# Head 1's clusters behind the first scores, and a reordered centroid prologue, in a blocked attention kernel

**Profiler page.** One profiled execution on the slowest core, in us unless ns is written; L12 is line 12 of the kernel. 1 busy time (PEld: TensorE's weight loads), 2 busy tenths in 40 slices (PEclk: granted clock), 3 DMA queues, 4 the chain that ended last, 5 costly groups with the idle time before them and its releaser, 6 DMA issues. The chain is left out here.

```text
span 724.3 us, 12862 instructions
## 1 busy us (share of the span) xinstructions
PE 639.8 (88%) x4596; PEld 575.3 (79%) x4596; DVE 443.0 (61%) x784; ACT 404.5 (56%) x767; POOL 293.3 (40%) x277
## 2 busy tenths in 40 slices
PE   2899999999999999689999998834998999999993
PEld 1798989898999999468888887724887989888883
DVE  5479898988889897074664654362653336555620
ACT  3388888888888898155446455112553335445520
POOL 3247676767776874652430100003133030431221
PEclk9999999999999999799999999965999999999998
DMA  4745455545555330521210000008566255665310
GB/s 122 211 110 138 112 152 138 152 121 144 132 154 143 89 88 3 184 108 59 73 44 29 14 15 30 14 15 305 165 230 211 88 175 179 231 216 199 118 34 13
DMA packets 37380, 86.11 MB, mean 119 GB/s; under 512 B 6719, under 2 KB 8895, under 8 KB 37314
## 3 DMA queue, kind: packets, MB, share of 16 engines
q1 hardware_dynamic: 33474, 75.78, 35.6%
q0 software_dynamic: 3840, 9.45, 3.9%
HBM read 53.74 MB, written 12.58 MB: 92 GB/s over the span
## 5 line engine op out<-in xcount | busy, mean ns | idle before, releaser
L448 DVE TENSOR_TENSOR p_lo<-t_ps,p_hi 128x384 f16<-128x384 f32 x192 | 104.0, 548 | 17.3 <-ACT p_hi L328 17.2
L328 ACT ACTIVATE p_hi<-t_ps 128x384 f16<-128x384 f32 x192 | 91.4, 488 | 40.6 <-PE t_ps L558 40.1
L443 DVE TENSOR_REDUCE neg_max<-s_ps 128x1 f32<-128x768 f32 x96 | 91.6, 954 | 20.0 <-PE s_ps L547 19.2
L558 PE MATMUL t_ps<-consts,p_exp 128*128 128x128 f32 x576 | 94.5, 280 | 8.8 <-DVE p_lo L448 7.7
L547 PE MATMUL s_ps<-KK,QQ 128*128 128x384 f32 x384 | 93.4, 366 | 0.0
L570 PE MATMUL pv_ps<-v_cut,p_hi 128*128 128x192 bf16 x576 | 90.0, 246 | 0.7 <-ACT pv_sb L328 0.5
L1242 POOL DMA_INDIRECT out<-x_t,info x24 | 24.3, 1011 | 161.8 <-ACT x_t L1251 125.5
L352 ACT ACTIVATE p_exp<-s_ps,neg_max 128x768 f32<-128x768 f32 x96 | 86.6, 902 | 1.7 <-DVE neg_max L443 1.7
L571 PE MATMUL pv_ps<-v_cut,p_lo 128*128 128x128 bf16 x576 | 87.4, 219 | 0.0
L558 PEld LDWEIGHTS t_ps<-consts,p_exp 128*128 128x128 f32 x576 | 70.7, 146 | 18.6 <-issue 11.8
L547 PEld LDWEIGHTS s_ps<-KK,QQ 128*128 128x128 f32 x384 | 64.7, 195 | 0.2 <-issue 0.2
(11 more groups left out here) (216 smaller groups left out, 1713.9 us busy)
## 6 DMA issues: line engine op xcount, KB each, us to landing
w_raw<-in_w SPq DMA_DIRECT2D x40, 512.0 KB, 3.9
x_t<-in_w SPq DMA_DIRECT2D x24, 512.0 KB, 3.6
QQ<-qk_hi SPq DMA_DIRECT2D x32, 192.0 KB, 3.2
KK<-qk_hi SPq DMA_DIRECT2D x32, 192.0 KB, 3.7
qk<-in_qT SPq DMA_DIRECT2D x16, 192.0 KB, 3.9
qk<-in_kT SPq DMA_DIRECT2D x16, 192.0 KB, 4.3
QQ<-qk_lo SPq DMA_DIRECT2D x16, 192.0 KB, 4.0
KK<-qk_lo SPq DMA_DIRECT2D x16, 192.0 KB, 4.0
```

The lines of the kernel that those rows point to most:

```text
L328: return nc.scalar.activation(out, in_, ACT.Copy, **kw)
L443: V.tensor_reduce(neg_max[:, g % PB:g % PB + 1], both(s_ps[g % 2]), AX.XY, ALU.max, negate=True).then_inc(max_done, 1)
L448: V.tensor_tensor(p_lo[g % PB][:, TH * i:TH * (i + 1), :], t_ps[i][:, 0:HALF].rearrange("p (k q) -> p k q", q=P), p_hi[g % PB][:, TH * i:T ...
L558: ins = nc.tensor.transpose(t_ps[i][:, P * k:P * (k + 1)], p_exp[g % PX][:, P * kt:P * (kt + 1)], ident)
```

**Old kernel.**

| | before |
|---|---|
| profiled execution | 726.12 us |
| span in the profile | 724.3 us |
| mean granted TensorE clock | 0.963 |
| PE busy | 639.8 us (88%) |
| DVE busy | 443.0 us (61%) |
| ACT busy | 404.5 us (56%) |
| POOL busy | 293.3 us (40%) |
| PE busy from 10 to 15, 15 to 20, 20 to 25 us | 2.77, 2.78, 2.20 us |
| PE busy from 30 to 35, 35 to 40 us | 5.00, 5.00 us |

**Reference program.**

```python
q_n = q / (norm(q) + 1e-6); k_n = k / (norm(k) + 1e-6); c_n = centroids / (norm(centroids) + 1e-6)
q_assign = argmax(einsum('bhsd,hcd->bhsc', q_n, c_n)); k_assign = argmax(einsum('bhsd,hcd->bhsc', k_n, c_n))
mask = q_assign[:, :, :, None] == k_assign[:, :, None, :]
scores = where(mask, q @ k.T / sqrt(64), -1e9)
attn = exp(scores - max(scores)); attn = attn / (sum(attn) + 1e-9)
x = attn @ v                      # then the transposed rows go through
x = moe(x, w_in, w_out, g_ln)     # a dense layer with softmax gating and layer norm
out = moe2(x, w_gate, w1, w2)     # 8 experts, one per token
```

**Patch.** On VectorE the clearing of head 1's halves of QQ and KK moves from the start to just before head 0's clusters, and the scales and `cent_w` are cleared first. The centroid squares and their sum move from ScalarE to VectorE; the two scaled copies of the centroids move from VectorE to ScalarE, behind `cut_high(0)`. ScalarE loads the table of the square root on a dummy value and that of the exponential straight after the real root. Head 1's logits stand behind the scores of tile 1, its `clusters` behind `maximum(1)`, its transposes and `mask_rows_out(1)` in step 0. Head 2's logits, once split over steps 0 and 1, are all in step 1. The first load of v is issued before the moves of head 0.

```diff
@@ -83,7 +83,7 @@
         cn2 = sb("cn2", [P, 2 * D], F32)
         cstat = sb("cstat", [P, 6], F32)
         sq = sb("sq", [P, D], F32)
-        exp_table = sb("exp_table", [P, 1], F32)
+        exp_table = sb("exp_table", [32, 2], F32)
         g_col = sb("g_col", [P, a["g_ln"].shape[1]], F32)
         dense_raw = [sb(f"dense_raw{r}", [P, FF], F32) for r in range(2)]
         ident16 = sb("ident16", [P, P], BF16)
@@ -106,6 +106,7 @@
         lo_moved = [sem(f"lo_moved{s}") for s in range(2)]
         mask_moved = [sem(f"mask_moved{s}") for s in range(2)]
 
+        one_hot_set, cent_root = sem("one_hot_set"), sem("cent_root")
         cleared, cent_step, cent_sq, cent_tr, cent_ready, ident_cut = (
             sem("cleared"), sem("cent_step"), sem("cent_sq"), sem("cent_tr"), sem("cent_ready"), sem("ident_cut"))
         q_scaled, hi_cut, lo_cut = sem("q_scaled"), sem("hi_cut"), sem("lo_cut")
@@ -207,14 +208,15 @@
             load_qk(0)
             sp.dma_start(consts[:, :], a["consts"]).then_inc(const_in, 16)
             load_qk(1)
+            load_v(0)
             sp.wait_ge(cleared, 2)
             move_hi(0)
             move_lo(0)
             move_mask(0)
-            load_v(0)
             load_qk(2)
             move_hi(1)
             move_lo(1)
+            sp.wait_ge(cleared, 3)
             move_mask(1)
             load_v(1)
             sp.dma_start(g_col[:, :], a["g_ln"]).then_inc(g_in, 16)
@@ -300,7 +302,7 @@
                 Gp.tensor_tensor(dense_piece(1, j), dense_raw[j % 2][:, :], dense_piece(0, j),
                                  ALU.subtract).then_inc(dense_step, 1)
 
-            Gp.memset(one_hot[:, :, :, :], 0.0).then_inc(cleared, 1)
+            Gp.memset(one_hot[:, :, :, :], 0.0).then_inc(one_hot_set, 1)
             cut_low(0)
             scale_q(1)
             cut_low(1)
@@ -371,17 +373,18 @@
                 act.wait_ge(xt_full, 2 * n + i + 1)
                 copy(x_t[:, n, HALF * i:HALF * (i + 1)], misc[:, 0:HALF]).then_inc(xt_out, 1)
 
-            act.wait_ge(cent_in, 16)
-            nc.scalar.activation(sq[:, :], cn[:, :], ACT.Square, accum_out=cstat[:, 0:1]).then_inc(cent_sq, 1)
-            act.wait_ge(cent_sq, 1)
-            nc.scalar.activation(cstat[:, 1:2], cstat[:, 0:1], ACT.Sqrt).then_inc(cent_sq, 1)
+            act.wait_ge(cleared, 1)
+            nc.scalar.activation(exp_table[:, 0:1], mask_scale[32:64, 0:1], ACT.Sqrt)
+            act.wait_ge(cent_step, 2)
+            nc.scalar.activation(cstat[:, 1:2], cstat[:, 0:1], ACT.Sqrt).then_inc(cent_root, 1)
+            nc.scalar.activation(exp_table[:, 1:2], mask_scale[32:64, 0:1], ACT.Exp)
             cut_high(0)
-            act.wait_ge(const_in, 16)
-            nc.scalar.activation(exp_table[:, :], ident[:, 0:1], ACT.Exp)
-            act.wait_ge(cleared, 2)
+            act.wait_ge(cent_step, 7)
+            for i in range(2):
+                ins = copy(cn2[:, D * i:D * (i + 1)], cn[:, :], scale=cstat[:, 5:6])
+            ins.then_inc(cent_sq, 1)
             cut_high(1)
             mask_rows_out(0)
-            mask_rows_out(1)
             for g, h, t, real in steps():
                 if real:
                     high(g, 0)
@@ -391,6 +394,8 @@
                     weighted_out(g - LAG)
                 if real:
                     high(g, 1)
+                    if g == 0:
+                        mask_rows_out(1)
                     if t == 1 and h + 2 < HEADS:
                         cut_high(h + 2)
                     if t == T - 1 and h + 2 < HEADS:
@@ -427,6 +432,8 @@
                 dve.wait_ge(pick, k + 4)
                 if h >= 1:
                     dve.wait_ge(oht_full, h)
+                else:
+                    dve.wait_ge(one_hot_set, 1)
                 mine = lg_eq[:, :, :].rearrange("p (t s) c -> p t s c", s=2)
                 best = lg_rank[:, :].rearrange("p (t s) -> p t s", s=2)
                 for s, op in enumerate((ALU.is_equal, ALU.not_equal)):
@@ -458,12 +465,11 @@
                 dve.wait_ge(inverse, 2 * h + 1)
                 V.reciprocal(recip[s][:, :], denom[s][:, :]).then_inc(inverse, 1)
 
-            for s in range(2):
-                V.memset(QQ[s][64:P, 1, :].bitcast(F32), 0.0)
-                V.memset(KK[s][64:P, 1, :].bitcast(F32), 0.0)
             V.memset(mask_scale[0:32, :], -FAR)
-            V.memset(mask_scale[32:64, :], 1.0)
-            V.memset(cent_w[:, :, :], 0.0).then_inc(cleared, 1)
+            V.memset(mask_scale[32:64, :], 1.0).then_inc(cleared, 1)
+            V.memset(cent_w[:, :, :], 0.0)
+            V.memset(QQ[0][64:P, 1, :].bitcast(F32), 0.0)
+            V.memset(KK[0][64:P, 1, :].bitcast(F32), 0.0).then_inc(cleared, 1)
             step = [0]
 
             def chain(ins):
@@ -471,9 +477,12 @@
                 step[0] += 1
                 dve.wait_ge(cent_step, step[0])
 
+            dve.wait_ge(cent_in, 16)
+            chain(V.tensor_tensor(sq[:, :], cn[:, :], cn[:, :], ALU.mult))
+            chain(V.tensor_reduce(cstat[:, 0:1], sq[:, :], AX.X, ALU.add))
             dve.wait_ge(qk_in[0], 32)
             V.tensor_scalar(qk[0][0:D, :], qk[0][0:D, :], SCALE, None, ALU.mult).then_inc(q_scaled, 1)
-            dve.wait_ge(cent_sq, 2)
+            dve.wait_ge(cent_root, 1)
             chain(V.tensor_scalar(cstat[:, 2:3], cstat[:, 1:2], 1e-30, None, ALU.max))
             chain(V.reciprocal(cstat[:, 3:4], cstat[:, 2:3]))
 
@@ -481,21 +490,22 @@
                                          ALU.mult, ALU.add))
             chain(V.tensor_scalar(cstat[:, 5:6], cstat[:, 4:5], 0.5, 1e-6, ALU.mult, ALU.add))
             chain(V.reciprocal(cstat[:, 5:6], cstat[:, 5:6]))
-            V.tensor_scalar(cn2[:, 0:D], cn[:, :], cstat[:, 5:6], None, ALU.mult)
-            chain(V.tensor_scalar(cn2[:, D:2 * D], cn[:, :], cstat[:, 5:6], None, ALU.mult))
             dve.wait_ge(const_in, 16)
             V.tensor_copy(ident16[:, :], ident).then_inc(ident_cut, 1)
-            dve.wait_ge(cent_tr, 1)
             for i in range(2):
+                dve.wait_ge(cent_tr, 1)
                 V.tensor_copy(cent_w[D * i:D * (i + 1), :, C * i:C * (i + 1)],
                               misc[D * i:D * (i + 1), 0:P].rearrange("p (h c) -> p h c", c=C)).then_inc(cent_ready, 1)
+            V.memset(QQ[1][64:P, 1, :].bitcast(F32), 0.0)
+            V.memset(KK[1][64:P, 1, :].bitcast(F32), 0.0).then_inc(cleared, 1)
             clusters(0)
-            clusters(1)
             for g, h, t, real in steps():
                 if real:
                     low(g, 0)
                 if 0 <= g + LEAD < G:
                     maximum(g + LEAD)
+                if g == -1:
+                    clusters(1)
                 if real:
                     low(g, 1)
                     if h + 2 < HEADS:
@@ -588,15 +598,13 @@
                 ins.then_inc(xt_full, 1)
 
             pe.wait_ge(const_in, 16)
-            pe.wait_ge(cent_step, 6)
+            pe.wait_ge(cent_sq, 1)
             nc.tensor.transpose(misc[:, 0:P], cn2[:, :], ident).then_inc(cent_tr, 1)
             pe.wait_ge(cent_ready, 2)
-            pe.wait_ge(cleared, 2)
+            pe.wait_ge(one_hot_set, 1)
             logits(0)
             pe.wait_ge(ident_cut, 1)
             turn_one_hot(0)
-            logits(1)
-            turn_one_hot(1)
             for g, h, t, real in steps():
                 if real:
                     turn(g, 0)
@@ -604,14 +612,18 @@
                     weighted(g - LAG)
                 if 0 <= g + LEAD < G:
                     scores(g + LEAD)
+                if g == -1:
+                    logits(1)
                 if real:
                     turn(g, 1)
-                    if t == 0 and h + 2 < HEADS:
+                    if g == 0:
+                        turn_one_hot(1)
+                    elif t == 0 and h + 2 < HEADS:
                         if h >= 4 and h % 2 == 0:
                             pe.wait_ge(xt_out, h - 2)
                         logits(h + 2, 0, TH)
                     if t == 1 and h + 2 < HEADS:
-                        logits(h + 2, TH, T)
+                        logits(h + 2, TH if h else 0, T)
                     if pair_of(h, t):
                         turn_x(*pair_of(h, t))
                     if t == T - 1 and h + 2 < HEADS:
```

**Estimate beforehand.** TensorE is nearly always busy from the first scores on, so starting them earlier should reach the end. Gains of 5.7 us, less 2.7, with some 1.3 perhaps regained: net 3.0 to 4.4, likeliest 3.9; 720.8 us, range 717.8 to 723.6.

**Outcome.** Run time went down by 0.66%.

The changed kernel takes 720.32 us (median of 10 runs, 718.95 to 722.26); the kernel before took 724.61 us beside it (10 runs, 722.1 to 728.5). The ratio is 0.9934, 95% interval 0.9917 to 0.9951, so the change saves 3.6 to 6.0 us. The profiled execution of the changed kernel took 719.61 us, with a span of 717.8 us and a mean granted TensorE clock given as 0.960.

What follows compares the result with a forecast made beforehand.

Steps and rivals of the forecast that it cites:

- Point 1: Before the first scores: centroid scaling copies on ScalarE should end near 7.3 us, bringing the transpose about 1.4 us sooner.
- Point 2: Before the first scores: head 0's one-hot pair, starting earlier, misses GpSimd's next subtraction, taking about 0.5 us: another 1.1 us.
- Point 3: First scores could have gone at about 21.1 us, but TensorE did head 1's work first, until 24.36: 3.2 us.
- Point 4: First steps: head 1's logits (2.74 us) and transposes (perhaps 0.8) meet about 0.8 us idle: 2.7 us given back, slow rate.
- Point 6: First steps: if TensorE's fast rate comes earlier along with the scores, some 1.3 us of the give-back is got back.
- The rival named in the forecast: Steps 0 and 1: head 1's clusters hold up VectorE and ScalarE, TensorE's fast rate comes later; 727 us, no own chance.

**Why the prediction was right.**

The forecast was 720.8 us, 3.9 us less than before, and 720.32 us was measured, a ratio of 0.9934 (0.9917 to 0.9951). The main cause of the gain is that the first scores start 6.1 us sooner, at 18.26 instead of 24.36 us; in an execution of the kernel before whose TensorE became fast as soon behind the first scores as in the changed kernel (3.5 us in both), the middle one of the 96 exponentials on ScalarE ("exponential 48") started at 155.93 us against 152.61, so 3.3 us of the 6.1 are kept. The measured medians differ by 4.3 us, and by 5.0 us in a later comparison; the rest is most likely how long TensorE stays at its slow rate (1.2 instead of 2.4 GHz), which differs between executions.

That the number came within 0.5 us is in part luck. The first scores came 0.4 us sooner than the forecast had it. The work put among the first steps gave back 2.8 us, where the likeliest gain of 3.9 us left 1.8 us for it. And about 1 us of the measured 4.3 is most likely lost by the kernel before to late starts of the fast rate, which is no term of the forecast's sum. The second and the third cancel.

**Point 1, the centroid scaling and the transpose, put at 1.4 us: right, 1.32 us.** On VectorE the second scaling had taken 1.80 us from 6.83, beside GpSimd's subtraction from 6.75 to 8.57; both copies take 0.59 us on ScalarE, and the transpose starts at 7.45 instead of 8.77 us.

**Point 2, the one-hot pair that misses GpSimd's next subtraction, put at 1.1 us: right, 1.17 us.** It takes 0.43 us from 12.97, with the subtraction starting at 14.00; before it took 1.60 us from 14.40, beside the subtraction from 13.91 to 15.71. The Trainium skill, in "GPSIMD Engine Reference", section "1. Specifications", says that GpSimd shares its SBUF interfaces with VectorE and that contention arises with VectorE instructions in a two-port mode or with two SBUF inputs. This trace agrees: the one-hot instructions have two SBUF inputs and were held, while a one-input reduction at 14.01 us beside the same subtraction took its usual 0.35 us. The centroid scaling of point 1 was held as well with one tensor input, 1.80 instead of 0.25 us for the scaling just before it; whether it ran in a two-port mode no trace shows. Missed in the forecast: head 1's one-hot pair gains in the same way, 0.43 instead of 1.14 us, since with v loaded sooner GpSimd has finished its subtraction on v by then, so that with the prologue alone changed the first scores came 3.34 us sooner rather than 2.5.

**Point 3, the wait of the first scores behind head 1's work, put at 3.2 us: right, 3.47 us.** With head 1 alone moved, the first scores started at 20.89 us, 2.3 us behind the last mask DMA's issue. The two parts together came to 6.10 us, against 5.7 forecast.

**Point 4, the give-back by head 1's logits and transposes among the first steps, put at 2.7 us at TensorE's slow rate and 1.4 us at its fast one: the step that was mis-sized.** With the fast rate 3.5 us behind the first scores in both, the way from the first scores to exponential 48 is 134.35 us in the changed kernel against 131.51 in the one before: 2.8 us given back at the fast rate. The forecast counted TensorE's matmuls alone. VectorE's rows of the changed kernel, behind the maximum of tile 1:

```profile
22.77 0.36 DVE L417 TENSOR_REDUCE lg_max<-misc 128x12 f32<-128x192 f32 x1 [0.62 <-PE misc L534]
23.17 0.36 DVE L419 TENSOR_TENSOR lg_eq<-misc,lg_max 128x192 f32<-128x192 f32 x1
23.56 0.36 DVE L425 TENSOR_TENSOR lg_eq<-lg_eq,consts 128x192 f32<-128x192 f32 x1
23.95 0.35 DVE L428 TENSOR_REDUCE lg_rank<-lg_eq 128x12 f32<-128x192 f32 x1
24.34 0.43 DVE L440 TENSOR_TENSOR one_hot<-lg_eq,lg_rank 128x96 bf16<-128x96 f32 x2
24.68 0.55 DVE L455 TENSOR_TENSOR p_lo<-t_ps,p_hi 128x384 f16<-128x384 f32 x1
```

and ScalarE's high part of tile 0, which the last of those rows needs:

```profile
23.13 0.49 ACT L330 ACTIVATE p_hi<-t_ps 128x384 f16<-128x384 f32 x1 [1.23 <-PE t_ps L568]
```

The high part was ready at 23.62 us, but VectorE stood in head 1's one-hot selection from 22.77 to 24.77 and began the low part at 24.68; VectorE's next maximum, which exponential 2 needs, stands behind it. Counted from exponential 0, the low part began at 3.77 us against 2.15 us in the kernel before with an early fast rate: 0.6 us of this is TensorE, whose transposes of tile 0 stand behind head 1's logits, and 1.0 us is VectorE. Exponential 3 started 8.30 us behind exponential 0, against 6.38 us. That is 1.9 of the 2.8 us. The other 0.9 us come between exponentials 3 and 9. For 0.4 us of it the rows show a VectorE instruction of head 2's clusters that takes longer beside GpSimd:

```profile
33.84 0.92 POOL L267 TENSOR_TENSOR v_cut<-v_rest,v_cut 128x384 bf16<-128x384 f32 x1
34.19 0.78 DVE L425 TENSOR_TENSOR lg_eq<-lg_eq,consts 128x192 f32<-128x192 f32 x1
```

The same instruction takes 0.35 us in the kernel before with an early fast rate, and exponential 6 starts 2.88 instead of 2.44 us behind exponential 5. In the second execution of the changed kernel it takes 0.73 us again, and with head 1 alone moved 0.35 us. So this part hangs on how GpSimd's work falls in time, which the forecast had not looked at. The last 0.5 us are not traced to one wait.

**Point 5, the order's own worth.** The prologue part alone, with 11.3 us of slow rate behind the first scores where the recorded kernel before had 11.6, shifts exponential 48 by 3.35 us. Moving head 1 starts the scores another 2.76 us sooner (21.02 to 18.26) and gives 2.84 us back (134.35 less 131.51): nothing is left of it when TensorE is fast early. This takes the prologue part to be the same shift with an early fast rate, which no execution shows. When it is slow for longer, the moved kernel loses less. From first scores to exponential 48 it took 134.60 us with 7.8 us of slow rate and 135.31 us with 8.5, of which 0.4 us is the instruction beside GpSimd just told, that the first of the two (head 1 alone moved) does not have. Drawn as a line between the kernel before's two executions (131.51 at 3.5 and 135.27 at 11.6, so 0.46 us for each microsecond), the old order would take 133.5 and 133.8 us there: a give-back of 1.1 and 1.5 us against 3.5 and 2.7 us by which the scores started sooner. That line is an estimate from two points; a third execution with the old order lies near it (133.10 us at 7.3, where the line has 133.3).

**Point 6, TensorE's rate, put at about 1.3 us got back if the fast rate came along with the scores: the mechanism was right, its certainty was not.** In the recorded kernel before, four score matmuls took 1.63 us at 28.64 us and 0.95 us only at 36.92; in another execution of the same instructions they took 0.95 us at 28.45, and exponential 48 came 3.70 us sooner. The clock records of the two traces begin, at full speed, at 35.98 and 27.91 us, and ahead of them the matmuls take the slow durations. The Trainium skill, in "TensorE: Matmul & The Clock Gate", section "What's actually happening", says that the default is the throttled state, that activity releases it, and that the same kernel can have different numbers of slow matmuls in different runs. The traces agree: every one starts at the slow rate, and it lasted 11.6 and 3.5 us behind the first scores in two executions of the kernel before, 3.5 and 8.5 us in two of the changed kernel.

With seven unused matmuls put into TensorE's idle times before the first scores, the kernel before took 721.90 us, a ratio of 0.9935 (0.9910 to 0.9960), as good as the whole change; the changed prologue with head 1 left in its old place and five such matmuls had a ratio of 0.9928 (0.9903 to 0.9954). Keeping TensorE busy is thus worth as much here as the change is. Executions with an early and a late rise would also account for the spread: 722.46 to 730.66 us for the kernel before in 25 runs and 718.34 to 727.49 with the prologue alone, but at most 3.6 us from lowest to highest in every kernel that moved head 1 or filled TensorE's idle times. The fastest runs of before and after, 722.1 and 718.95 us, are 3.2 us apart, near the 3.3 us of the two profiles with an early fast rate; the medians are 4.3 us apart. That the difference is made up of executions with a late rise is inferred from this, not shown, since the timed runs without a profile do not show their matmuls, and the parts behind exponential 48 differ by 1.6 and 1.3 us among the eight profiles too.

**The rival named in the forecast**, that head 1's work would open gaps and bring the fast rate later, to 727 us, did not come: gaps there were (TensorE waits 0.69 us for the one-hot rows before 24.82 us), but the rise came 3.5 and 8.5 us behind the first scores, against 11.6 and 3.5 before.

Left open: what sets the moment of the rise in one execution. With TensorE idle for only 0.5 us from 8.7 us to the first scores it came at 28.4 us in one kernel; with 0.6 us idle from 10.1 us to the first scores it came at 24.7 us in another. Unused matmuls in the changed kernel itself were not tried.

**What to carry to other kernels.**

Where a prologue leaves TensorE idle, a profile pair is no measure of a change in it: find where the matmul durations halve in each trace, and compare executions in which that lies equally far behind the first dense work. Work moved from an idle prologue into pipelined first steps costs what it takes on each engine in the chain of those steps, here VectorE (1.0 us) more than TensorE (0.6 us), and with an early fast rate it gave back about all that it had won. Short VectorE instructions with two inputs in SBUF are best placed where GpSimd is idle: one pair took 0.43 instead of 1.60 us.

**What the runs showed of the hardware that was not expected.**

The moment at which TensorE reaches its fast rate differed by 8.1 us between two executions of one kernel (27.91 and 35.98 us) whose rows up to the first scores agree within 0.1 us, and was worth 3.7 us. The clock record itself starts only at that moment, so the views' 1.00 ahead of it is no measurement. A slow rate of 3.5 instead of 0.3 us behind the first scores cost only 0.6 us: the eight score matmuls take 2.93 instead of 1.79 us, exponential 0 comes 0.56 us later, and then TensorE waits for that exponential, 0.80 instead of 1.38 us. With unused matmuls in idle times before the scores the rise came at 24.7 us in one kernel and at 28.4 us in another; with one profile of each, that they moved it is not shown, only that the runs of both kernels are as fast and as close together as the changed kernel's.
